# The first up product between the halves of the first scores, the second between the two turns of the keys

### What was edited?

TensorE's order at the start of a slot was: both halves of scores(0), turn_keys(0, 0), up(0, 0), turn_keys(0, 1), up(0, 1), adds(0). It becomes: first half of scores(0), up(0, 0), second half of scores(0), turn_keys(0, 0), up(0, 1), turn_keys(0, 1), adds(0). For this scores takes the pairs that it is to do. The instructions themselves, and the orders of the other engines, stay the same.

```diff
--- before.py
+++ after.py
@@ -255,16 +255,16 @@
                     g = pr * CU + j
                     return t[p, g * CH:(g + 1) * CH]
 
-                def scores(j):
-
-                    if j == 0:
+                def scores(j, pairs_=range(PAIRS)):
+
+                    if j == 0 and pairs_[0] == 0:
                         pe.wait_ge(s["ld_v"][par], 16 * (b + 1))
                         at_least("xr_copied", CU * (u - 1))
                         if not static or u >= 2:
                             pe.wait_ge(s["lg_copied"], CU * (u - 1) + 1)
                     at_least("x_split", CU * u + j)
                     at_least("u_added", 2 * (CU * u + j))
-                    for pr in range(PAIRS):
+                    for pr in pairs_:
                         if j == 0 and pr % (PAIRS // 2) == 0:
                             pe.wait_ge(s["q_made"], 4 * u + pr // (PAIRS // 2) * 2 + 2)
                             pe.wait_ge(s["k_made"], 4 * u + pr // (PAIRS // 2) * 2 + 2)
@@ -343,12 +343,14 @@
                     mm.then_inc(s["lg_ready"], 1)
 
                 if has_att:
-                    scores(0)
+                    scores(0, range(PAIRS // 2))
+                up(0, 0)
+                if has_att:
+                    scores(0, range(PAIRS // 2, PAIRS))
                     turn_keys(0, 0)
-                up(0, 0)
+                up(0, 1)
                 if has_att:
                     turn_keys(0, 1)
-                up(0, 1)
                 if has_att:
                     adds(0)
                     values(0)
```

More of the change, by code:

```diff
@@ L345, in slot @@
                 if has_att:
-                    scores(0)
-                    turn_keys(0, 0)
+                    scores(0, range(PAIRS // 2))
                 up(0, 0)
                 if has_att:
+                    scores(0, range(PAIRS // 2, PAIRS))
+                    turn_keys(0, 0)
+                up(0, 1)
+                if has_att:
                     turn_keys(0, 1)
-                up(0, 1)
                 if has_att:
```

### What did one profiled run look like?

One profiled execution on the slowest core, in us unless ns is written; L12 is line 12 of the kernel. 1 busy time (PEld: TensorE's weight loads), 2 busy tenths in 40 slices (PEclk: granted clock), 3 DMA queues, 4 the chain that ended last, 5 costly groups with the idle time before them and its releaser, 6 DMA issues. The chain is left out here.

```text
span 1111.0 us, 15039 instructions
## 1 busy us (share of the span) xinstructions
PE 896.2 (81%) x5652; PEld 798.7 (72%) x5652; DVE 786.1 (71%) x1215; ACT 374.5 (34%) x650; POOL 190.7 (17%) x156
## 2 busy tenths in 40 slices
PE   0003799799899979989997998999799970499997
PEld 0003687698698868869886886988698850499997
DVE  4999679789869978987997798799620015266672
ACT  4004313432443443244344324434112122245450
POOL 0442012011101201210120121012001116210101
PEclk9999969899899989989998999999899985699999
DMA  9213231023104112320411231011001127475740
GB/s 251 68 43 99 82 111 48 27 65 103 54 16 146 41 36 65 104 55 16 146 39 37 63 105 54 15 51 36 15 15 57 36 91 284 169 237 189 250 153 23
DMA packets 48970, 97.11 MB, mean 87 GB/s; under 512 B 4902, under 2 KB 39224, under 8 KB 48896
## 3 DMA queue, kind: packets, MB, share of 16 engines
q1 hardware_dynamic: 32656, 72.91, 21.0%
q10 hardware_dynamic: 13680, 18.68, 5.8%
q0 software_dynamic: 2560, 4.51, 1.1%
HBM read 83.70 MB, written 15.77 MB: 90 GB/s over the span
## 5 line engine op out<-in xcount | busy, mean ns | idle before, releaser
L919 POOL TENSOR_TENSOR s_gsb<-s_asb,s_bsb 128x384 f32<-128x384 f32 x96 | 114.7, 1195 | 672.5 <-ACT s_bsb L479 672.5
L247 PE MATMUL ps<-s_wo,s_gsb 128*128 128x384 f32 x576 | 200.6, 487 | 0.0
L273 PE MATMUL ps<-s_qk 48*128 48x128 f32 x384 | 47.3, 327 | 147.1 <-DVE s_qk L772 141.6
L273 PEld LDWEIGHTS ps<-s_qk 48*128 48x128 f32 x384 | 34.8, 219 | 157.3 <-issue 104.4
L247 PEld LDWEIGHTS ps<-s_wo,s_gsb 128*128 128x128 f32 x576 | 106.2, 190 | 53.1 <-POOL s_gsb L919 0.3
L233 PE MATMUL ps<-s_xh,s_wah 128*128 128x384 f32 x288 | 84.0, 402 | 3.7 <-ACT s_asb L479 2.5
L479 ACT COPY s_asb<-ps 128x384 f32<-128x384 f32 x96 | 45.9, 478 | 117.0 <-PE ps L233 113.5
L479 ACT COPY s_bsb<-ps 128x384 f32<-128x384 f32 x96 | 45.6, 475 | 77.2 <-PE ps L233 77.2
L233 PE MATMUL ps<-s_xl,s_wah 128*128 128x384 f32 x288 | 69.5, 352 | 0.0
L233 PE MATMUL ps<-s_xh,s_wbh 128*128 128x384 f32 x288 | 68.7, 347 | 0.0
L233 PE MATMUL ps<-s_xh,s_wal 128*128 128x384 f32 x288 | 68.0, 345 | 0.0
(11 more groups left out here) (190 smaller groups left out, 2047.5 us busy)
## 6 DMA issues: line engine op xcount, KB each, us to landing
s_wo<-in_w_out ACTq DMA_DIRECT2D x95, 192.0 KB, 2.4
e_w1s<-in_w SPq DMA_DIRECT2D x8, 1536.0 KB, 6.4
e_w2s<-in_w SPq DMA_DIRECT2D x8, 1536.0 KB, 7.2
s_gre<-in_are_t SPq DMA_DIRECT2D x16, 336.0 KB, 3.3
s_gim<-in_aim_t SPq DMA_DIRECT2D x8, 672.0 KB, 5.3
s_qk<-in_k_t SPq DMA_DIRECT2D x8, 672.0 KB, 7.4
s_qk<-in_q_t SPq DMA_DIRECT2D x8, 672.0 KB, 5.3
s_vt<-in_v_t SPq DMA_DIRECT2D x8, 576.0 KB, 6.2
```

What stands on the lines that cost most here:

```text
L247: mm = pe.matmul(ps[:, DOWN + t, 0:DM], gsb[:, n % 2, t * P:(t + 1) * P], wo[:, f % WO_BUFS], start=(f == 0), stop=(f == NF1 - 1))
L273: mm = pe.matmul(ps[:, SC + v, pr * CH:(pr + 1) * CH], lanes(kf, pr, j, v), lanes(qf, pr, j, v), start=(c == 0), stop=(c == 1))
L919: pool.tensor_tensor(gsb[:, x % 2], asb[:, x % 2], bsb[:, x % 2], ALU.mult).then_inc(s["g_ready"], 1)
```

### What were the times without the change?

| | |
|---|---|
| median of 3 runs | 1115.8 us |
| lowest and highest | 1109.71 and 1117.63 us |
| the profiled execution, own time | 1112.78 us |
| its span, first to last instruction | 1111.0 us |
| mean granted TensorE clock | 0.938 of full |
| TensorE busy with matmuls | 896.2 us (81%) |
| VectorE busy | 786.1 us (71%) |
| ScalarE busy | 374.5 us (34%) |
| GpSimd busy | 190.7 us (17%) |

### What happened to the run time?

The kernel now needs 1.1% less time.

The changed kernel takes 1102.2 us (median of 6 runs, 1099.95 to 1102.75), where the kernel before, run beside it, took 1115.2 us (6 runs, 1109.71 to 1117.63): a ratio of 0.9886, with a 95% interval of 0.9860 to 0.9912. The profiled execution of the changed kernel took 1102.21 us, against 1112.78 before.

A forecast was written before the change was run, and what follows sets the result against it. Bound: TensorE and VectorE holding each other up at the start of slots 1 to 7, until adds(0). 1112.8 - 8.4 = 1104.4 us for the profiled execution, 1107.4 from the median; forecast 1106.5 us, range 1099.6 to 1112.5.

The forecast's parts named there:

- The likeliest case: The forecast's own case for the whole kernel: 7 to 11 us saved, chance 0.45.
- the sum: Over slots 1 to 7: 5.2 + 0.4 x (13.2 - 5.2) = 8.4 us saved, 1.2 us a slot.
- Part 1: up(0, 0) fits TensorE's idle gap before the second half of scores, at most 3.02 us of 5.16 to 5.39, costing nothing.
- Part 2: up(0, 1) takes up(0, 0)'s old place; at the same clock the second turn keeps its delay, 38.49 us over seven slots.
- the sign: What the trace should show: second turn 4.5 to 5.7 us after the start of the second half of scores.
- the ceiling: Upper bound over seven slots: the second turn starts once ScalarE has copied the first keys, saving 13.2 us.
- Part 3: Nothing between second turn and adds(0) but ScalarE's copy: 1.25 to 1.63 us each, saving 5.2 us in sum.
- the clock: TensorE's clock in the seven gaps: with 3.5 us idle, six still fall before the second half of scores, the seventh after.
- floor: Lower bound of the saving over slots 1 to 7: 5.2 us.
- It reaches the end: After adds(0) the slot is a chain through three engines, so all of the saving counts, slot 7 included.
- GpSimd at no price: GpSimd's first-pair product moves beside VectorE's L637: 0 to 2 us, taken as 0; by the skill's rule 5.6 us.
- The slower rival: Clock stays low before adds(0), adds and values slow, 3.2 us a slot; with four slots 7.6 us slower; chance 0.07.

The follow-up runs named there:

- experiment 6: Changed kernel with a throwaway up(0, 1) behind up(0, 0), between the halves of scores(0); 1101.6 us, ratio 0.9887.
- experiment 2: Changed kernel with up(0, 1) put back behind the second turn, up(0, 0) staying between the score halves; 1122.9 us, ratio 1.0101.
- experiment 5: Kernel before the change, with a throwaway up(0, 0) between the halves of scores(0), the true one at its old place; 1115.9 us, ratio 1.0014.
- experiment 3: Changed kernel with up(0, 1) also moved between the halves of scores(0), none left between the two turns; 1136.9 us, ratio 1.0209.
- experiment 9: Changed kernel with throwaway constant matmuls in slot 0, five calls for each missing up, six for a down; 1111.6 us, ratio 0.9986.

### Why was the prediction right, and where not?

Forecast were 1106.5 us; measured were 1102.2, inside the range of 1099.6 to 1112.5. The likeliest case said 7 to 11 us saved; between the profiled executions it was 10.6, between the medians 13.0. Of that, 8.15 us lie in slots 1 to 6 and at most 1.5 behind them, which is the size of the 8.4 that the sum gave; the rest is of the size of slot 0's scatter.

- **Part 1, free in the gap:** right in time. Even at half clock (slot 1, 3.05 us) up(0, 0) ended 2.4 us before T, and experiment 6 shows room for nine more. By itself it isn't worth anything, though: experiment 2 lost 7.8 us.
- **Part 2, the second turn at the old place or earlier:** it came 3.5 us earlier in sum; the forecast's 8.4 less the 5.2 of part 3 gave 3.2. It came 4.36 to 5.72 us after T, where the sign named 4.5 to 5.7: 5.70 and 5.72 in slots 6 and 7, at half clock, 4.36 in the best slot. In slot 4 the turn waited 0.51 us for ScalarE's copy and came at T + 5.37, the kind of bound that the ceiling was worked out from.
- **Part 3, 1.25 to 1.63 us from turn to adds:** measured 1.17 to 1.57. The term was 5.2 us and is 5.8.
- **The step that failed is the clock:** "With 3.5 us idle instead of 5.3, six of seven would still fall before T". Of the idle stretches left, those of slots 2 to 6 had a mean clock of 1.00. In slots 1 to 4 the scores at T ran at full speed, in slot 5 the second half of them slowed down, and only slots 6 and 7 did them at half. The consequence was nevertheless small, because in slots 1 to 5 the clock then fell behind T and up(0, 1) ran mostly at half: 0.5 of the way from floor to ceiling instead of 0.4. What the nine matmuls bought in the gap was a later fall, not none; experiment 5 shows the same with a throwaway block, but experiment 2, with the same gap, does not. The hint that they "may put the fall off further" stood in the text; it should have carried the term. That the term came out near all the same was in part luck.
- **It reaches the end:** of 9.00 us at adds(0) in slots 1 to 6, 8.15 are in the spacing of the T's. Slot 7 did not gain "the same way": adds came 0.3 us earlier there, and what follows was 1.5 us shorter; of the other 1.1 I can't tell whether they are the change's, since over the profiles of all orders this last stretch took 317 to 322 us.
- **GpSimd at no price:** right. The product now starts beside VectorE's L639 (the old L637), but behind its start, and VectorE's operation keeps its length:

```profile
402.00 0.96 DVE L639 TENSOR_TENSOR s_tp<-s_tp 112x768 f32<-112x768 f32 x1
402.37 1.44 POOL L921 TENSOR_TENSOR s_gsb<-s_asb,s_bsb 128x384 f32<-128x384 f32 x1 [13.82 <-ACT s_bsb L481]
```

  It is the product that pays: 1.44 us here and 1.14 to 1.55 in slots 1 to 5, where one that no operation of VectorE overlaps takes 1.00 (slot 6, at 691.84). So the 5.6 us that the forecast worked out beside the page on GpSimd weren't paid. The Trainium skill ("SBUF — State Buffer", SBUF: two separate sides) says that between a GpSimd operation that reads SBUF and one of VectorE with two inputs in SBUF the shared pair of ports goes to whichever starts first, and the other blocks; the trace agrees, here (1.44) and in the earlier trace rows, where the product came first and L759 paid with 1.75.
- **The slower rival** didn't come true, but its mechanism is real, and larger than I priced it: 4.8 us a slot in experiment 3, where I had 3.2 by counting adds and values alone; the products behind them slow down too. Experiments 3 and 6 show that the change's gain rests on the nine matmuls of up(0, 1) behind T.
- **The total** lies 4 us below the forecast. The medians are 13.0 us apart and the profiles 10.6, and slots 1 to 6 with the rest behind them give 9.6. The rest is of the size of slot 0's scatter, which the forecast didn't know of. The 3 us by which the median lay over the profiled run, 2.1 of which are in the forecast, have probably the same source: that run had one of the two shortest slots 0 of ten.

### What carries over to other kernels?

Moving work out of a critical stretch pays only if the last thing in front of the critical operation goes as well: judge the order as a whole by when that operation starts, and at which clock. Of the work that could go, leave one block of full-width matmuls (384 columns here) ahead of narrow products (48 to 128 columns) that follow idle waits. With all of it moved the operation started no later and the kernel was 2% slower than before the change, since the clock stayed at half behind it. Where no real work is left for that place, a few throwaway matmuls may do it, but their length has to be taken from a trace first: at 3.4 to 4.1 us a place they cost more than they gave. A kernel with two or three calls a place, and two more pieces of work moved, reached 1086.7 us, while the changed one takes 1102.2. And look at each slot: the profile of the fastest kernel still has one where the clock was lost.

### What did the runs show of the hardware that was not expected?

- TensorE can be busy for 10 us without its clock coming up. In experiment 3 adds, values and the next products ran back to back from 218.83 to beyond 225.26, all at the lengths of 1.2 GHz (3.30, 3.54, 1.99 us); TensorE was busy for all of the 10 us from 218.83, at a granted clock of 0.50. It isn't so every time: in slot 2 the clock was back when adds(0) ended, at 324.4. The Trainium skill ("TensorE: Matmul & The Clock Gate", What's actually happening) says "the default state is throttled, and activity releases the throttle"; slot 2 agrees, slot 1 doesn't within its 10 us.
- The clock can rise while TensorE does nothing. In slot 1 of the changed kernel up(0, 0) ran at half clock (mean 0.55 in its window), and in the idle 2.38 us behind it the mean was 0.87; the scores at T ran at full speed (0.49 us per four).
- The clock column is not to be trusted at the kernel's start. In the second profile of the kernel before, the stretch from 95 to 116 us is listed (window, TensorE) with a clock of 1.00, while adds takes 3.31 us in it:

```profile
95.00:116.00 21.00, 11.63 (x66) 1.00 0.65 220
```

- An fp32 matmul call on constants of 128 x 384 is two instructions and takes 0.66 us at full clock (experiment 9: six calls from 109.27 to the next operation's start at 113.21), one instruction 0.33. Three of up's matmuls of the same width, on float32r operands, start 0.52 us before the next three (225.78 and 226.30 in slot 1), 0.17 each: a fourth of an fp32 call.
